# Moving the routing of a tile one slot later and dividing VectorE's attention work around the gate

### What is the reference?

```python
# attention, per head: state is 48 x 48
y[t]  = r[t] @ (state + (u * k[t]) outer v[t])
state = w[t][:, None] * state + k[t] outer v[t]
# MLP: 384 -> 2048 -> 384, 3072 tokens
h = x @ w_in;  g = h * cos(h);  x = g @ w_out
# soft mixture: 8 experts, 4 slots each
logits = x @ phi
d = exp(logits - logits.max(0)); d /= d.sum(0) + 1e-9
slot_input = d.T @ x
slot_out[e] = relu(slot_input[e] @ w1[e]) @ w2[e]
c = exp(logits - logits.max(1)); c /= c.sum(1) + 1e-9
out = c @ slot_out
```

### What was edited?

The routing starts at slot 3 of the next tile instead of slot 2, and its later steps get new distances (tables `PE_POST`, `DVE_POST`, `ACT_POST`). On VectorE the bounds move from step 2 to step 5, the prefix scan and the diagonal blocks are cut into halves, the decays move behind the gate, one triangle of quad 1 moves ahead of it, and the triangles and the verdict of step 9 move behind it. Ahead of tile 0 the late pieces run after the others of the same slot.

```diff
@@
-POST_SLOT = 2
+POST_SLOT = 3
+
+PE_POST = {"x2T": [0, 1, 2], "logits": 3, "tokens": 6, "weights": 8, "sums": 10}
+DVE_POST = {"max": 3, "tokens": 7, "weights": 9, "sums": 11}
+ACT_POST = {"exps": 7}
@@ ScalarE, post: step 0 <= step < DK and 7 are now PE_POST["x2T"] and ACT_POST["exps"]
@@ TensorE, post: steps 3, 5, 8, 10 are now logits 3, tokens 6, weights 8, sums 10
@@ VectorE, post: steps 4, 6, 9, 11 are now max 3, tokens 7, weights 9, sums 11
@@ VectorE
+            def prefix_half(q, start, pp):
+                cols = slice(pp * TT, (pp + 1) * TT)
+                return v.tensor_tensor_scan(r_end[q][:, cols], zp[q][:, cols], start[:, cols], 0.0, ALU.mult, ALU.add)
+
+            def half_of_blocks(T, q, hh):
+                wait(dve, diag_done, T, QUADS, q + 1)
+                return v.copy_predicated(
+                    A[:, hh, :, :, :].rearrange("p c a n -> p (c a) n"),
+                    ident[:, :].bitcast(I32).rearrange("p (b n) -> p b n", b=1).broadcast_to([P, CHUNKS, P]),
+                    diag[q][:, :, :, hh:hh + 1].rearrange("p c a o -> p (c a) o").broadcast_to([P, CHUNKS, P]))
+
+            def early_triangle(T, q, hh):
+                if hh == 0:
+                    y_of_last(dve, T, q)
+                j = use_of(q, f"a01h{hh}")
+                b = bank_of(j)
+                wait(dve, ab_full[b], T - 1, uses_per_tile(b), j // 2 + 1)
+                triangle(A, (0, 1), hh, ab[b]).then_inc(ab_read[b], 1)
+
             def attention(T, q, step):
-                if step == 0:
-                    decays(T, q)
                 if step == 2:
                     scale(T, q, seed)
-                    bounds(q)
                 if step == 3:
-                    prefix(T, q, seed)
+                    prefix_wait(T, q)
+                    prefix_half(q, seed, 0)
                 if step == 4:
                     reading(T, q)
+                if step == 5:
+                    bounds(q)
+                if step == 6 and q == 1:
+                    early_triangle(T, q, 0)
+                if step == 7:
+                    if q == 0:
+                        diagonal_sum(T, q, r_tok)
+                    else:
+                        half_of_blocks(T, q, 0)
+                if step == 8 and q == 0:
+                    half_of_blocks(T, q, 1).then_inc(spread, 1)
                 if step == 9:
                     j = use_of(q, "a2h0")
                     wait(dve, ab_full[bank_of(j)], T - 1, uses_per_tile(bank_of(j)), j // 2 + 1)
                     for c in range(CH - 1):
                         next_state(T, q, c)
+                    if not carries(T):
+                        j = use_of(q, "a2h1")
+                        wait(dve, ab_full[bank_of(j)], T - 1, uses_per_tile(bank_of(j)), j // 2 + 1)
+                        next_state(T, q, 2)
+
+            def attention_late(T, q, step):
+                if step == 0:
+                    decays(T, q)
+                if step == 3:
+                    prefix_half(q, seed, 1).then_inc(chain, nth(own))
+                if step == 6:
+                    if q == 0:
+                        early_triangle(T, q, 0)
+                        early_triangle(T, q, 1)
+                    else:
+                        early_triangle(T, q, 1)
+                        diagonal_sum(T, q, r_tok)
+                if step == 7:
+                    if q == 0:
+                        half_of_blocks(T, q, 0)
+                    else:
+                        half_of_blocks(T, q, 1).then_inc(spread, 1)
+                if step == 9:
+                    j = use_of(q, "a2h0")
                     triangle(A, (2,), 0, ab[bank_of(j)]).then_inc(ab_read[bank_of(j)], 1)
                     j = use_of(q, "a2h1")
                     wait(dve, ab_full[bank_of(j)], T - 1, uses_per_tile(bank_of(j)), j // 2 + 1)
-                    if not carries(T):
-                        next_state(T, q, 2)
                     with nc.allow_low_precision(reason="whole numbers up to FLAG_GOOD"):
                         v.tensor_reduce(verdict[q][:, :], ab[bank_of(j)][0:1, FLAG_AT:FLAG_AT + FLAGS], X, ALU.add).then_inc(verdict_done, 1)
                     triangle(A, (2,), 1, ab[bank_of(j)]).then_inc(ab_read[bank_of(j)], 1)
-            def attention_late(T, q, step):
-                if step == 7:
-                    diagonal_sum(T, q, r_tok)
-                    diagonal_blocks(T, q, A).then_inc(spread, 1)
-                if step == 6:
-
-                    y_of_last(dve, T, q)
-                    for hh in range(2):
-                        ...
@@
             for slot in range(FIRST_SLOT, 0):
                 for T, q, step in quads_at(0, slot):
                     attention(T, q, step)
+                for T, q, step in quads_at(0, slot):
+                    attention_late(T, q, step)
```

More of the change, by code:

```diff
@@ L801, in post @@
             def post(T, step):
-                if 0 <= step < DK:
+                if step in PE_POST["x2T"]:
                     wait(act, pb_full, T, POST_USES, step + 1)
                     a.copy(x2T[:, step, :], pb[:, 0:TT]).then_inc(pb_read, 1)
-                if step == 7:
+                if step == ACT_POST["exps"]:
                     wait(act, max_done, T, 1, 1)
@@ L1109, in post @@
                     last.then_inc(pb_full, 1)
-                if step == 3:
+                if step == PE_POST["logits"]:
                     if T == 0:
@@ L1119, in post @@
                     last.then_inc(pb_full, 1)
-                if step == 5:
+                if step == PE_POST["tokens"]:
                     wait_apart(pe, (pb_read, T, POST_USES, DK + 1))
                     t.transpose(pb[:, 0:CS], lT[:, :], ident[0:CS, 0:CS]).then_inc(pb_full, 1)
-                if step == 8:
+                if step == PE_POST["weights"]:
                     wait_apart(pe, (exp_done, T, 3, 2), (pb_read, T, POST_USES, DK + 2))
                     t.transpose(pb[:, 0:CS], lT[:, :], ident[0:CS, 0:CS]).then_inc(pb_full, 1)
-                if step == 10:
+                if step == PE_POST["sums"]:
                     wait(pe, pb_read, T, POST_USES, DK + 3)
@@ L1345, in prefix, with prefix_wait @@
             def prefix(T, q, start):
+                prefix_wait(T, q)
+                v.tensor_tensor_scan(r_end[q][:, :], zp[q][:, :], start[:, :], 0.0, ALU.mult, ALU.add).then_inc(chain, nth(own))
+            def prefix_half(q, start, pp):
+                cols = slice(pp * TT, (pp + 1) * TT)
+                return v.tensor_tensor_scan(r_end[q][:, cols], zp[q][:, cols], start[:, cols], 0.0, ALU.mult, ALU.add)
+            def prefix_wait(T, q):
                 if T > 1:
@@ L1350, in prefix @@
                 chained()
-                v.tensor_tensor_scan(r_end[q][:, :], zp[q][:, :], start[:, :], 0.0, ALU.mult, ALU.add).then_inc(chain, nth(own))
             def reading(T, q):
@@ L1560, in post @@
             def post(T, step, own):
-                if step == 4:
+                if step == DVE_POST["max"]:
                     wait(dve, pb_full, T, POST_USES, DK + 1)
@@ L1570, in post @@
                     v.tensor_scalar(neg_max[:, :], new_max[:, :], -1.0, None, ALU.mult).then_inc(max_done, 1)
-                if step == 6:
+                if step == DVE_POST["tokens"]:
                     wait(dve, pb_full, T, POST_USES, DK + 2)
@@ L1577, in post @@
                                     ALU.subtract).then_inc(pb_read, 1)
-                if step == 9:
+                if step == DVE_POST["weights"]:
                     wait(dve, pb_full, T, POST_USES, DK + 3)
                     v.tensor_copy(dtok[:, :, :], pb[:, 0:CH * NS].rearrange("p (c n) -> p c n", n=NS)).then_inc(pb_read, 1)
-                if step == 11:
+                if step == DVE_POST["sums"]:
                     wait(dve, pb_full, T, POST_USES, DK + 4)
```

### What did one profiled run look like?

The page is one execution under the profiler, slowest core; times in us unless marked ns, Lnnn a source line. Parts: engine busy times, 40 slices in busy tenths (PEclk is TensorE's granted clock), DMA queues, the critical chain, the costliest instruction groups (busy, mean ns, idle before and its releaser), DMA issues.

```text
span 643.1 us, 12219 instructions
## 1 busy us (share of the span) xinstructions
PE 587.3 (91%) x4610; PEld 528.8 (82%) x4610; DVE 414.3 (64%) x834; ACT 366.2 (57%) x804; POOL 244.2 (38%) x196
## 2 busy tenths in 40 slices
PE   2826998999999999999999999999999999998984
PEld 2625997989898989999899989998989899996363
DVE  8868868585878476857777676858775543353222
ACT  1334664675756675665657475657565757575021
POOL 3713663444344434443434434444344323323000
PEclk9956899999999999999999999999999999999798
DMA  9929142341322214141414140403110009988339
GB/s 328 285 86 323 38 136 81 94 140 35 101 73 81 94 38 136 38 136 38 136 38 137 38 136 1 154 21 127 47 38 19 3 18 363 390 327 294 102 114 279
DMA packets 47459, 81.35 MB, mean 127 GB/s; under 512 B 4256, under 2 KB 29984, under 8 KB 47392
## 3 DMA queue, kind: packets, MB, share of 16 engines
q1 hardware_dynamic: 47392, 80.48, 38.1%
HBM read 71.02 MB, written 4.72 MB: 118 GB/s over the span
## 4 chain that ended last, share of the span: by engine, by line
PE 53%; DVE 23%; ACT 13%; issue 5%; DMA 3%; SPq 1%; POOL 1%; DVEq 0%; ACTq 0%; POOLq 0%
PE hb L1083 20%; PE yb L1098 17%; DVE A L1373 5%; DVE zs L1323 4%; ACT ang L790 3%; DVE ang L1547 3%; PE ab L947 3%; ACT ang L792 3%; PE ab L941 2%; DVE A L1362 2%; DVE ang L1555 2%; PE ab L959 2%; DMA over_att<-w_dram 2%; DVE diag L1369 2%; ACT ang L779 2%
## 5 line engine op out<-in xcount | busy, mean ns | idle before, releaser
L666 POOL TENSOR_TENSOR g_lo<-ang,g_hi 128x384 fp32r<-128x384 f32 x128 | 150.3, 1175 | 300.6 <-ACT g_hi L784 300.6
L1083 PE MATMUL hb<-x_hi,win 128*128 128x384 f32 x768 | 227.7, 350 | 10.5 <-DVE x_lo L1540 6.6
L1098 PE MATMUL yb<-wout,g_hi 128*128 128x384 f32 x768 | 196.5, 336 | 0.0
L1083 PEld LDWEIGHTS hb<-x_hi,win 128*128 128x128 f32 x768 | 142.8, 190 | 22.5 <-DVE ang L1555 7.2
L1098 PEld LDWEIGHTS yb<-wout,g_hi 128*128 128x128 f32 x768 | 139.2, 189 | 0.4 <-POOL g_lo L666 0.2
L1547 DVE SCALAR_TENSOR_TENSOR ang<-ang,hb 128x384 f32<-128x384 int32 x128 | 70.5, 551 | 99.4 <-ACT ang L779 97.8
L1083 PE MATMUL hb<-x_lo,win 128*128 128x384 f32 x384 | 130.1, 339 | 0.0
L779 ACT ACTIVATE ang<-hb 128x384 int32<-128x384 f32 x128 | 62.7, 490 | 116.9 <-PE hb L1083 116.9
L1098 PE MATMUL yb<-wout,g_lo 128*128 128x384 f32 x384 | 129.0, 336 | 0.0
L1555 DVE SCALAR_TENSOR_TENSOR ang<-ang,hb 128x384 f32<-128x384 f32 x128 | 70.0, 547 | 69.9 <-ACT ang L792 69.9
L790 ACT ACTIVATE ang<-ang 128x384 f32<-128x384 f32 x128 | 67.4, 527 | 59.9 <-DVE ang L1547 59.9
(11 more groups left out here) (237 smaller groups left out, 668.4 us busy)
## 6 DMA issues: line engine op xcount, KB each, us to landing
over_att<-w_dram SPq DMA_DIRECT2D x8, 1536.0 KB, 12.7
zs<-zs_dram SPq DMA_DIRECT2D x16, 384.0 KB, 3.6
zp<-zp_dram SPq DMA_DIRECT2D x16, 384.0 KB, 4.5
kT<-k_by_channel_dram SPq DMA_DIRECT2D x16, 384.0 KB, 5.0
rT<-r_by_channel_dram SPq DMA_DIRECT2D x16, 384.0 KB, 6.5
over_win<-w_dram SPq DMA_DIRECT2D x4, 1536.0 KB, 12.8
over_wout<-w_dram SPq DMA_DIRECT2D x4, 1536.0 KB, 7.6
v_tok<-v_by_token_dram SPq DMA_DIRECT2D x16, 288.0 KB, 3.5
```

Of the source, the lines that this page charges most:

```text
L666: g.tensor_tensor(g_lo[(T * NF + f) % RING][:, :], ang[f % 2][:, :], g_hi[(T * NF + f) % RING][:, :].bitcast(F32), ALU.subtract).then_inc( ...
L1083: last = t.matmul(hb[f % 2][:, 0:TT], win[:, f, w, k, :], x[:, k, :], start=(n == 0), stop=(n == 3 * DK - 1))
L1098: last = t.matmul(yb[c][:, 0:DM], gx[(T * NF + f) % RING][:, c * P:(c + 1) * P], wout[:, f, w, :], start=(f == 0 and n == 0), stop=(f == N ...
```

### How long did it take before?

| what | value |
|---|---|
| time, median of 3 (range) | 645.3 us (644.79 to 645.72) |
| the profiled execution: its own time, span | 644.8 us, 643.1 us |
| TensorE busy | 587.3 us, 91% |
| VectorE busy | 414.3 us, 64% |
| ScalarE busy | 366.2 us, 57% |
| GpSimd busy | 244.2 us, 38% |
| mean granted TensorE clock | 0.97 of full speed |

### What happened to the run time?

Change in run time: +0.9%.

| | before | after |
|---|---|---|
| time, median of 7 runs | 645.72 us | 651.37 us (648.09 to 651.97) |
| ratio to before, 95% interval | | 1.009 (1.0074 to 1.0106) |
| profiled execution: time, span | 644.8, 643.1 us | 650.99, 649.3 us |
| TensorE, VectorE busy | 587.3, 414.3 us | 585.6, 438.6 us |
| matrix instructions | 4610 | 4610 |

The account below looks back on a forecast made before the run. The prediction took TensorE to bound the kernel where the change acts, with no matrix work added, so only removed stalls could win: 645.3 - 1.5 (start) - 2 (steady tiles) = 641.8 us, range 638.0 to 645.5.

Parts of the forecast that it names:

- the start of tile 0: Second quad's gate put before its decays: half of TensorE's 2.87 us wait counted as gained, 1.5 us.
- the steady tiles: Stalls of 0.9 us each, partly removed and partly given back in slot 3: net gain 0.3 us, about 2 over seven.
- The step that failed, steady tiles: Slot 3: gate, triangle, verdict and triangle follow one another, a new TensorE stall of roughly 0.6 us before the scaled states.
- The way to the other side: Late triangles and verdict hold TensorE 1.3 us a tile, start gives nothing: about 648 us; slower by over 0.2%: 0.12.
- the short waits: Steady tiles: TensorE's waits for the scaled states (2.4 us in all) and for the routing's inputs should go.

### Why was the prediction wrong?

The prediction forecast 641.8 us: 1.5 us off at the start of tile 0, 2 us off in the steady tiles. Measured were 651.37 against 645.72 us, slower by 5.65.

**The main cause is the verdict behind the gate.** With nothing but the verdict put back ahead of the gate, the changed kernel took 642.98 us instead of 651.37 (0.9956 of the kernel before instead of 1.009). The verdict is one number for each quad, by which TensorE chooses between the usual path and a general one: its sequencer has to read it into a register and branch on it before it may start the next matrix product of the attention, that of the scaled states. The product started 1.20 to 1.40 us after the verdict in every tile of the changed kernel. Seven times (quad 1 of tile 1 and quad 0 of tiles 2 to 7) TensorE then had nothing else to do: waits of 1.18 to 1.71 us. With the verdict back they are 0.33 to 0.78 us. This is confirmed for the changed kernel. By itself the late verdict costs less: beside the old division of everything else it took the kernel with only the routing shifted from 0.9937 to 0.9999 of the kernel before, about 4.0 us. In that trace TensorE was held 1.0 us at the gate before and came later; that this is why it costs less is a reading of the trace, not tested.

- *The step that failed, steady tiles.* The prediction said that gate, triangle, verdict and triangle would follow one another and hold TensorE 0.6 us in slot 3, and that the steady tiles would gain 0.3 us each. The place of the stall was right, but it let the product start when the last triangle ended, and counted nothing for TensorE's reading of the verdict. The stall was 1.36 or 1.71 us. With the verdict early it was 0.55 to 0.78, about the 0.6 that the prediction had for the triangles. A number for it was in the trace of before: in quad 1 of tile 1 the product came 1.21 us after the verdict, with TensorE waiting for 0.23. In one changed tile the verdict was done at 208.55; with 1.2 us behind it the product cannot start ahead of 209.75, and it started at 209.87. The way to the other side that the prediction named had a stall of the right size, 1.3 us a tile, but no reading of the verdict in it; it put it down to the triangles, had the start give nothing, and came to about 648 us.
- *The steady tiles' sum came out by luck.* From one tile's product of the scaled states in quad 0 to the next tile's, the changed kernel took 67.42 us where the clock did not drop, against 67.86, a gain of 0.4 where 0.3 was forecast. Two misses met: the stall was more than twice as long as forecast, and the waits for the gate behind the decays (5.4 us in the middle stretch with the routing's shift alone) were gone, which the prediction had not counted there. With the verdict back it was 66.72 us, 1.14 less than before.
- *The clock.* In the changed kernel, two of the three waits of 1.71 us between 112 and 520 us were followed by a stretch at half the granted clock, 1.2 instead of 2.4 GHz:

```profile
345.70:349.20 3.50, 3.50 (x36) 2.96 (x32) 0.77 (x3) 0.93 (x2) 0.00 (x1) 0.51 0.82 259
482.20:485.70 3.50, 3.50 (x37) 3.05 (x32) 0.83 (x3) 0.98 (x2) 0.06 (x1) 0.51 0.00 0
```

  These are busy times of two stretches, with the granted clock third from the end, 0.51. The tile with the first drop took 69.36 us and its like without a drop 67.74, so each costs about 1.6 us. With the verdict ahead of the gate there was no drop there. The tiles without a drop became 0.6 to 0.8 us shorter; 0.7 us a tile over seven tiles and the two drops give 4.9 + 3.2 = 8.1 us, against 8.4 measured. This compares one trace of each kernel; they also differ by 1.0 us ahead of the first such wait, and by 0.9 us the other way at the end.
- *The start of tile 0, the second step that failed.* The prediction counted 1.5 us of gain from putting the gate before the decays; by tile 1's first product of the scaled states the changed kernel was 4.1 us behind (84.39 us against 80.28, in two traces whose second slots begin within 0.3 us of each other). The wait of 2.87 us fell to 0.76, but the scans then fell together with GpSimd's subtraction of the weights and took 5.99 us instead of 3.85, and the next gate was waited for 5.16 us. With GpSimd's 3.57 us operation moved one slot on, the scans took 2.78 us and the kernel 648.72 us: 2.65 us of the loss. The prediction had seen that the scans would delay the next angle, not that they would get longer. How the rest of the start divides is open: with the whole attention of tile 1 divided as before the kernel took 652.16 us, no less than the changed one. The first 82 us were 2.4 us shorter there, but that was lost by 142 us to a wait of 2.71 us, where the old pieces of tile 1 and the new ones of tile 2 met, and to the half clock behind it. No run has both repairs, the early verdict and the later GpSimd operation.
- *The routing's shift.* That it removes the short waits was right, and worth more than the rows of waits said. Alone it took the kernel to 641.65 us (0.9937), 0.87 us less per tile, although the listed waits of the middle stretch came to 4.1 us before and 5.4 us with the shift. The ends of matrix instructions are modelled, so short gaps need not show as waits; what exactly went is not shown. Left out of the prediction was the last tile, where the routing's sums wait 1.81 us for VectorE; this wait stands in the traces of all kernels with the shift and not in that of the new division alone, whose routing keeps its old order.
- *The new division* as a whole, which holds the late verdict and the late decays, is what makes the kernel slower: alone it took 654.44 us, 1.0149 of before. The two halves add up: 9.7 us more and 4.1 us less make 5.6, and 5.65 was measured for the whole. Its waits for the product of the scaled states were 0.97 to 1.37 us in both quads.

### What carries over to other kernels?

Before moving an instruction behind something, list who reads its result, sequencers and branches too: a reduction of 0.15 us that a branch on TensorE depends on is worth more of VectorE's early time than a triangle of 0.44 us. Where the releaser that the profile names ended long before the wait did, measure the distance from each other input of the wait over all tiles; the one whose distance has a fixed floor is the first to test, by moving it alone. A wait taken away on the busiest engine lets it arrive earlier at the next dependency, so ask what that one has to spare, and prefer to try the parts of a change apart: here one half was worth 4.1 us less and the other 9.7 us more.

### What did the runs show of the hardware?

- Reading one number from SBUF (on-chip memory) into a register of TensorE's sequencer, with the branch on it, put at least 1.20 us between VectorE's reduction and the first matrix instruction behind it in the changed kernel. The load itself is 0.30 us (median of 16), the register operations behind it 0.15, the branch 0.21. VectorE's sequencer loads the same number before its next angle (0.30 us in the changed tile shown).
- A VectorE scan stood still while GpSimd worked. Of the 96 scans of the decays the median was 0.398 us and the longest 3.605 us, as long as the GpSimd operation of 3.57 us that ran beside it; with that operation moved away the longest was 1.174 us, and that one began beside another GpSimd operation, of 1.03 us. The kernel before had the same thing in small: one scan of 1.58 us beside a GpSimd operation of 1.54, within the 3.85 us of its six scans. In the changed kernel:

```profile
L1328 DVE TENSOR_TENSOR_SCAN zs<-zs,ends x96: 390/398/3605, 5.5 to 476.9; 128x128 f32<-128x128 f32 x96
```

  Those are the shortest, the median and the longest in ns. The Trainium skill states this under "SBUF — State Buffer", section "Who interferes with whom": a VectorE instruction with two SBUF inputs contends with a GpSimd instruction that reads SBUF, and the ports that they share are an exclusive lock. The trace agrees: the scan of 3.605 us began 0.24 us behind the GpSimd operation and ended 0.28 us behind its end.
- Two of the three waits of 1.71 us in the middle of the changed kernel were followed by 3.4 us at half clock (1.2 instead of 2.4 GHz), the third, in front of 209.87 us, was not. So the same wait costs 1.7 us in one tile and 3.3 us in another. With GpSimd's operation one slot later, and likewise with the old division in tile 1, all three such waits (1.71 to 1.74 us) were followed by half clock. No wait of 1.35 to 1.40 us was, in any trace of this case.
